# Attention, tanh layer and expert layer in one kernel: operands laid out turned by the host, 32x32 block turns on VectorE in place of TensorE turns, another small-value formula for the tanh

## The edit

The host lays out x twice (rows, and turned: head dimension on partitions), the state turned, the weights in the order in which they are loaded. The kernel loads the turned forms, so stages f = 7 to 9 are gone. The scores S^T (now at f = 9) are copied by ScalarE and turned by VectorE as 32x32 blocks (`max_states`); since 32 states are one block, that is all that the softmax over states needs. The finished weights are turned back the same way (`turn_back`). `second_product` swaps its operands for t < 8, so that x2^T comes out, which the gate reads as it is; VectorE turns 32x32 blocks of it to rows for the store (`make_rows`), whose columns are permuted, and the host permutes the rows of w1 to match. The small-h formula takes a tanh and a square on ScalarE and one operation less on VectorE. Everything else around these is moved to fit: loads, waits, buffers, `keep_clock` counts. The diff, cut to its core:

```diff
@@ SP's queue
+            def load_xT(b):
+                for i in range(2):
+                    sp.dma_start(xT[:, 2 * i:2 * i + 2, :], x_cols[b, :, 2 * i:2 * i + 2, :]).then_inc(xT_loaded, 16)
+            def store_rows(t):
+                sp.wait_ge(rows_made, t + 1)
+                for q in range(P // Q):
+                    sp.dma_start(x2_dram[t * T:t * T + S, P * q:P * (q + 1)].rearrange("(b l) m -> l b m", l=Q),
+                                 x2_rows[Q * q:Q * (q + 1), :, :]).then_inc(x2_stored, 16)
-            load_x(0)
+            load_xT(0)
             load_win(0)
             load_wout(0)
             load_win(1)
             load_wout(1)
             load_win(2)
+            load_x(0)
+            sp.wait_ge(scores_done, 1)
+            load_wout(2)
             load_win(3)
-            load_wout(2)
-            sp.wait_ge(consts_made, 6)
-            sp.dma_start(wg[:, :, 0:E], w_gate.rearrange("(k p) e -> p k e", p=P)).then_inc(gate_w_loaded, 16)
+            load_wout(3)
+            load_state(1)
+            sp.dma_start(wg[:, :, :, :], w_gate).then_inc(gate_w_loaded, 16)
...
             for t in range(1, B):
                 if t + 1 < B:
-                    sp.wait_ge(stage_done, STAGES * t + 1)
+                    sp.wait_ge(sums_done, t + 1)
+                    load_x(t + 1)
+                    sp.wait_ge(G_done, NB * t)
                     load_state(t + 1)
-                store_x2(t - 1)
+                store_rows(t - 1)
                 if t + 1 < B:
-                    sp.wait_ge(stage_done, STAGES * (t + 1))
-                    load_x(t + 1)
+                    sp.wait_ge(x2_stored, ROWS_16 * t)
+                    load_xT(t + 1)
@@ GpSimd, the loop over chunks
                 if t + 1 < B:
+                    if f == 10:
+                        shift(t + 1)
                     if f == 12:
-                        shift(t + 1)
-                    if f == 13:
                         normalize(t + 1)
@@ ScalarE
-                nc.scalar.activation(u[:, c % 2, 0:n], h, ACT.Square, scale=SQ ** 0.5).then_inc(v_made, 1)
-                nc.scalar.activation(th[:, c % 2, 0:n], h, ACT.Tanh)
+                nc.scalar.activation(u[:, c % 2, 0:n], h, ACT.Tanh, scale=INNER).then_inc(v_made, 1)
+                nc.scalar.activation(th[:, c % 2, 0:n], h, ACT.Tanh, scale=-1.0)
+                act.wait_ge(v_made, c + 1)
+                nc.scalar.activation(u[:, c % 2, 0:n], u[:, c % 2, 0:n], ACT.Square, scale=OUTER).then_inc(poly_made, 1)
                 nc.scalar.activation(big[:, c % 2, 0:n], h, ACT.Square, scale=0.5 ** 0.5 / SMALL).then_inc(big_made, 1)
...
                 if t > 0:
-                    if f in (4, 5):
-                        for i in range(2 * (f - 4), 2 * (f - 4) + 2):
-                            turn_copy(t - 1, i)
-                    if f == 6:
-                        logits_copy(t - 1, LT)
+                    if f == 5:
+                        logits_copy(t - 1, LT[t])
...
                 if t + 1 < B:
-                    if 7 <= f < 11:
-                        attn_stage(t + 1, f - 7)
+                    if f == 9:
+                        copy_scores(t + 1)
+                    elif f == 10:
+                        exp_states(t + 1)
                     elif f == 11:
                         exp_tokens(t + 1)
-                        attn_stage(t + 1, 4)
                     elif f == 12:
                         make_G_hi(t + 1, 0)
-                        exp_states(t + 1)
-                    elif f > 12:
-                        attn_stage(t + 1, f - 8)
+                    elif f == 13:
+                        copy_E2(t + 1)
+                    elif f == 14:
+                        make_A_hi(t + 1)
+                    elif f == 15:
+                        divide_sums(t + 1)
@@ VectorE
             def max_states(b):
+                dve.wait_ge(ST_copied, b + 1)
+                nc.vector.transpose(a, sp1[:]).then_inc(S_turned, 1)
                 a3 = a.rearrange("p (q n) -> p q n", n=NS)
-                dve.wait_ge(S1_copied, b)
+                dve.wait_ge(S_turned, b)
                 nc.vector.tensor_reduce(m1[:], a3, AX.X, ALU.max).then_inc(m1_made, 1)
+            def turn_back(b):
+                dve.wait_ge(a_ready, b)
+                dve.wait_ge(E2_turned, b + 1)
+                nc.vector.transpose(a_back, a).then_inc(a_back_made, 1)
+            def make_rows(t, ks):
+                for k in ks:
+                    dve.wait_ge(y_copied, C * t + k + 1)
...
+                    last = nc.vector.transpose(x2_rows[:, :, Q * k:Q * (k + 1)], x2T[:, k, :].rearrange("p (t l) -> p t l", l=Q))
...
-                nc.vector.scalar_tensor_tensor(uu, uu, LIN, uu, ALU.add, ALU.mult).then_inc(poly_made, 1)
-                nc.vector.scalar_tensor_tensor(uu, uu, 1.0, h, ALU.add, ALU.mult).then_inc(near_made, 1)
+                nc.vector.scalar_tensor_tensor(uu, uu, 1.0, h, ALU.subtract, ALU.mult).then_inc(near_made, 1)
...
+                    if f in (3, 4):
+                        make_rows(t - 1, (2 * f - 6, 2 * f - 5))
...
                 if t + 1 < B:
-                    if f == 10:
+                    if f == 9:
+                        max_states(t + 1)
+                    elif f == 10:
                         max_tokens(t + 1)
                     elif f == 11:
-                        max_states(t + 1)
+                        sum_states(t + 1)
                     elif f == 12:
                         make_G_lo(t + 1, 0)
-                        sum_states(t + 1)
                         sum_tokens(t + 1)
+                    elif f == 13:
+                        turn_back(t + 1)
                     elif f == 14:
                         make_A_lo(t + 1)
@@ TensorE
-                    for q, (l, r) in enumerate(((g_hi, wout_hi), (g_hi, wout_lo), (g_lo, wout_hi))):
-                        last = mm(y_bank(t, i), l[:, c % GR, ts], r[:, f, :], f == 0 and q == 0, f == FC - 1 and q == 2)
+                    for q, (w, g) in enumerate(((wout_hi, g_hi), (wout_hi, g_lo), (wout_lo, g_hi))):
+                        if t < B:
+                            l, r = w[:, f, part], g[:, c % GR, :]
+                        else:
+                            l, r = g[:, c % GR, part], w[:, f, :]
+                        last = mm(y_bank(t, i), l, r, f == 0 and q == 0, f == FC - 1 and q == 2)
...
                 if t + 1 < B:
-                    if 7 <= f < 12:
-                        attn_stage(t + 1, f - 7)
+                    if f == 9:
+                        if t == 0:
+                            pe.wait_ge(sread_copied, 1)
+                        else:
+                            pe.wait_ge(logits_made, t)
+                        scores(t + 1)
                     elif f == 12:
-                        pe.wait_ge(S1_copied, t + 1)
+                        pe.wait_ge(ST_copied, t + 2)
                         make_G(t + 1, 0)
-                    elif f > 12:
-                        attn_stage(t + 1, f - 8)
+                    elif f == 13:
+                        turn_E2(t + 1)
+                    elif f == 15:
+                        sum_x(t + 1)
...
-            pe.wait_ge(consts_made, 3)
-            keep_clock(2)
-            attn_stage(0, 0)
-            keep_clock(1)
-            attn_stage(0, 1)
-            attn_stage(0, 2)
-            attn_stage(0, 3)
-            keep_clock(1)
-            attn_stage(0, 4)
+            pe.wait_ge(consts_made, 2)
+            keep_clock(3)
+            scores(0)
+            keep_clock(4)
             pe.wait_ge(win_loaded[0], 16)
             make_G(0, 0)
-            keep_clock(9)
-            attn_stage(0, 6)
-            pe.wait_ge(consts_made, 8)
+            keep_clock(12)
+            pe.wait_ge(consts_made, 5)
             pe.wait_ge(gate_w_loaded, 16)
```

More of the change, by code:

```diff
@@ L49, in attention_moe_kernel @@
     RING = 4
-    STAGING = 3
     EW = 4 * K * FE
@@ L126, in attention_moe_kernel @@
         blank = sread_buf[:, 0:2 * TW].bitcast(I32)
+        zeros = sread_buf[:, 768:1024]
         xg = [Araw[:, 3072:3584], Araw[:, 3584:4096]]
+        LT = [Araw[:, 2048 * ((t + 1) % 2):2048 * ((t + 1) % 2) + 512] for t in range(B + 1)]
         LT_last = sread_buf[:, 0:256]
@@ L342, in width @@
             return S if t < B else SR
-        def stages_done(b, st):
-            return STAGES * b + (11 - st if b == 0 and st in (5, 6) else st) + 1
         def y_bank(t, i):
@@ L381, in _ @@
-            load_x(0)
+                before_it = [m for m in range(n) if STAGED_IN[m] == STAGED_IN[n]]
+                if before_it:
+                    wait_split(sp, before_it[-1])
+                sp.dma_start(staging[STAGED_IN[n]], w_out[n, :, :]).then_inc(wraw_loaded[n], 16)
+            load_xT(0)
             load_win(0)
@@ L633, in exp_tokens, with make_A_hi, divide_sums @@
+            def make_A_hi(b):
+                act.wait_ge(a_back_made, b)
```

(51 more changed lines are left out.)

462 lines of the change are left out of this document (179 added, 283 removed).

## What the kernel has to compute

```python
def attn(x, state):                      # both reads go out, tokens first
    a  = softmax(scale * x @ state.T);  xread = a  @ state
    a2 = softmax(scale * state @ x.T);  sread = a2 @ x
    return concatenate([xread, sread], axis=2)
def moe(x, w_in, w_out):                 # 4608 rows, 512 -> 2048 -> 512
    h = x @ w_in
    return (h - tanh(h)) @ w_out
def moe2(x, w_gate, w1, w2):             # 8 experts, 512 -> 1024 -> 512
    idx = argmax(x @ w_gate)             # one expert for a row
    return gate_w * (relu(x @ w1[idx]) @ w2[idx])
```

## The kernel as it stood

| | us |
|---|---|
| median of three executions | 1239.67 |
| the profiled execution's own time | 1242.07 |
| its span | 1240.2 |
| TensorE busy, matmuls | 1204.5 (97%) |
| VectorE busy | 756.9 (61%) |
| ScalarE busy | 630.6 (51%) |
| GpSimd busy | 523.2 (42%) |

### Its profile

One profiled execution on the slowest core, in us unless ns is written; L12 is line 12 of the kernel. 1 busy time (PEld: TensorE's weight loads), 2 busy tenths in 40 slices (PEclk: granted clock), 3 DMA queues, 4 the chain that ended last, 5 costly groups with the idle time before them and its releaser, 6 DMA issues.

```text
span 1240.2 us, 20348 instructions
## 1 busy us (share of the span) xinstructions
PE 1204.5 (97%) x6718; PEld 955.4 (77%) x6719; DVE 756.9 (61%) x1047; ACT 630.6 (51%) x1089; POOL 523.2 (42%) x380
## 2 busy tenths in 40 slices
PE   6899999999999999999999999999999999999995
PEld 5677777777777777777777877888888888888884
DVE  3998788788887888878879678300232323291400
ACT  3666566566665665666654553333333333333332
POOL 3443243243343432433434154444555555554543
PEclk9999999999999999999999999999999999999998
DMA  8210303003002030040001114411333333362210
GB/s 252 70 53 9 63 1 69 3 1 69 3 21 51 1 68 4 1 69 1 35 1 68 69 53 145 148 37 51 102 117 102 111 104 109 109 209 77 89 42 32
DMA packets 75006, 81.22 MB, mean 65 GB/s; under 512 B 52159, under 2 KB 52159, under 8 KB 73922
## 3 DMA queue, kind: packets, MB, share of 16 engines
q1 hardware_dynamic: 55570, 60.26, 17.2%
q0 software_dynamic: 7568, 20.03, 4.8%
q10 hardware_dynamic: 11808, 0.15, 0.5%
HBM read 61.70 MB, written 20.02 MB: 66 GB/s over the span
## 4 chain that ended last, share of the span: by engine, by line
PE 81%; DVE 7%; POOL 5%; ACT 3%; issue 3%; DMA 0%; DVEq 0%; ACTq 0%; POOLq 0%
PE ps L1156 73%; PE ps L1461 2%; POOL g_lo L573 2%; POOL xx L503 1%; POOL xx L498 1%; PE ps L1178 1%; PE ps L1273 1%; PE ps L1251 1%; DVE W L997 1%; DVE u L1012 1%; DVE W L999 1%; ACT th L665 1%; DVE u L1005 1%; ACT big L666 1%; PE ps L1220 1%
## 5 line engine op out<-in xcount | busy, mean ns | idle before, releaser
L1156 PE MATMUL ps<-W,A 128*128 (+1 forms) x1872 | 446.9, 394 | 3.2 <-DVE W L999 1.8
L1156 PEld LDWEIGHTS ps<-W,A 128*128 128x128 f32 x1872 | 345.5, 188 | 73.5 <-issue 4.8
L573 POOL TENSOR_TENSOR g_lo<-u,g_hi 128x512 fp32r<-128x512 f32 (+1 forms) x144 | 184.9, 1284 | 433.6 <-ACT g_hi L672 413.8
L1156 PE MATMUL ps<-wout,g_hi 128*128 128x512 f32 x1088 | 339.8, 393 | 0.2 <-POOL g_lo L573 0.2
L1156 PEld LDWEIGHTS ps<-wout,g_hi 128*128 128x128 f32 x1088 | 204.8, 188 | 43.8 <-POOL g_lo L573 0.7
L1156 PE MATMUL ps<-A,G 128*128 128x512 f32 x768 | 211.4, 411 | 7.3 <-DVE u L1014 5.1
L1156 PE MATMUL ps<-wout,g_lo 128*128 128x512 f32 x544 | 212.7, 391 | 0.0
L1012 DVE COPY_PREDICATED u<-big,th 128x512 f32<-128x512 uint8 (+1 forms) x144 | 181.8, 1263 | 22.6 <-DVE u L1009 22.3
L1156 PEld LDWEIGHTS ps<-A,G 128*128 128x128 f32 x768 | 136.3, 190 | 70.6 <-issue 39.3
L997 DVE CAST W<-xn 128x1024 fp32r<-128x1024 f32 x28 | 21.5, 767 | 267.5 <-PE ps L1156 267.2
L664 ACT ACTIVATE u<-ps 128x512 f32<-128x512 f32 (+1 forms) x144 | 82.6, 573 | 115.0 <-PE ps L1156 91.6
(11 more groups left out here) (191 smaller groups left out, 1216.5 us busy)
## 6 DMA issues: line engine op xcount, KB each, us to landing
xn<-in_moe_w SPq DMA_DIRECT2D x32, 512.0 KB
xn<-in_x SPq DMA_DIRECT2D x32, 256.0 KB
x_rows<-xx SPq DMA_DIRECT2D x8, 1024.0 KB
spare<-in_moe_w SPq DMA_DIRECT2D x16, 512.0 KB
sp<-in_moe_w SPq DMA_DIRECT2D x16, 512.0 KB
win<-in_moe_w_in SPq DMA_DIRECT2D x4, 1024.0 KB, 11.3
Araw<-in_moe_w_out SPq DMA_DIRECT2D x6, 512.0 KB, 4.5
spare<-in_moe_w_out SPq DMA_DIRECT2D x2, 512.0 KB, 8.1
```

The source lines that it names most:

```text
L573: nc.gpsimd.tensor_tensor(g_lo[:, c % GR, 0:n], u[:, c % 2, 0:n], g_hi[:, c % GR, 0:n], ALU.subtract).then_inc(g_lo_made, 1)
L1156: return nc.tensor.matmul(o, l, r, start=start, stop=stop)
```

## Timing with the edit

The edit saved 2.5% of the run time.

The changed kernel takes **1207.58 us** (median of four executions, 1206.30 to 1209.01) against 1239.95 us for the kernel before on the same chip (four executions, 1238.25 to 1240.76). The ratio is 0.9745, 95% interval 0.9733 to 0.9757. The forecast was 1211.0, with a range of 1196 to 1230.

What follows compares the result with a forecast made beforehand. TensorE, 97% busy, was taken to bound the kernel. Removed turns (-41.3 us), new stalls (+13.3) and the start (-0.4) summed to -28.4, from 1239.67 to 1211.3 us; range 1196 to 1230.

Steps and rivals of the forecast that it cites:

- A: The forecast case: TensorE stalls of 1 to 3.5 us a group, 1205 to 1222 us; chance 0.50.
- the walk: Engine queues followed over f = 8 to 14 of a group: stalls of 1.9 us in each of seven groups, 13.3 us.
- B: Rival: no new wait, TensorE's issue is all; 1194 to 1198 us, up to 1202 with small stalls; chance 0.22.
- Turns, 41.3 us: TensorE in the dense groups: 380 turns removed, 47.5 eights at 0.87 us each, 41.3 us less.
- The stall at f = 13 for g(11): TensorE wants g(11) at 21.5 us after ScalarE's start on f = 8, ready at 22.1: stall of 0.6 us.
- `turn_E2`, 1.3 us: TensorE reaches turn_E2 at 26.2 us, G's low part ends at 27.5: stall of 1.3 us a group.
- The chain itself: First tanh to near 2.1 us, exp_states starting with shift's end, chunk 11 some 3 us late, block turn 1.22 us.
- The start, -0.4 us: First product waits for gate weights, landing at 25.3 us: 0.4 us saved, bounds 4.3 saved and 2 lost.
- The expert phase, "nothing": Expert loop from about 757 us: taken as unchanged; a change in its length would show the prediction wrong.
- The formula: ScalarE's added operation per chunk: h to g goes from 4.8 to 5.3 us; L1005 was not on this path.
- C: Rival: block turns at twice the reduce (skill estimate 2.5 us), 1218 us, or a stall dropping the clock, 1229; chance 0.18.
- D: Rival: slower than before, VectorE's block turns at f = 9 and 13 taking 3.5 us or more; 1245 at 3.76; chance 0.07.

Runs made afterwards that it cites:

- e6_best_expert_f7: The changed kernel with best_expert called at f = 7 instead of f = 8: 1211.19 us, ratio 0.9781.
- e7_turns_back: The changed kernel with 16 unread turns of the identity a group given back to TensorE, at f = 7 and 8: 1221.93 us, ratio 0.9865.
- e9_both: The changed kernel with exp_states moved to f = 11 and best_expert to f = 7, nothing else: 1194.09 us, ratio 0.9642.
- e4_old_formula: The changed kernel with the old small-h formula (square on ScalarE, polynomial on VectorE): 1230.29 us, ratio 0.9933.

## Afterwards

### Why the prediction was right, and where its steps were off

- **Right, the sum and its shape**: 28.4 us less were forecast and 32.4 came; A, stalls of 1 to 3.5 us a group, is what happened: between the changed kernel and the one without its stalls lie 1.7 us a group (77.72 to 76.03), where the walk had 1.9. The middle groups are 4.6 us shorter than before (82.30 to 77.72), 3.8 forecast and under the 5 that would have meant B. That the sum came as near as it did is partly luck, since it has errors of both signs, below. TensorE still bounds most of a group; what stops it comes from VectorE's queue and from `shift`.
- **Turns, 41.3 us, too small.** The step of a chunk falls by 0.90 to 0.94 us for eight turns, not by the 0.87 that TensorE is busy with them. 47.5 eights at 0.92 are 43.7. A whole middle group without its stalls is 6.27 us shorter for its 6.5 eights, 0.96 each; part of that is 0.10 to 0.13 us less in each of the steps with the scores, with the first G and with the sum over x, which no experiment explains.
- **The stall at f = 13 for g(11), misplaced.** It came at f = 12 for g(10). The step that failed is VectorE's: I let `best_expert` end at 7.4 and near(9) start at 7.5 after chunk 8; near(9) started at 308.83, 8.5 after ScalarE's start on chunk 8 (300.33). `best_expert` took 3.2 us (305.61 to 308.83) instead of the 2.1 of the earlier trace rows, 1.69 of them L980's three small additions beside GpSimd's g_lo. Then L1032 of chunk 10 took 1.96. My walk had not tested g(10) against TensorE at all, since f = 12 looked early enough. What I forecast at f = 13, 0.6 us for chunk 11, is there as soon as the earlier stall is taken away: 1.05 in e6_best_expert_f7, 0.89 in e7_turns_back. In e6_best_expert_f7 the walk can be laid beside the trace: `shift` ends 15.9 us after ScalarE's start on chunk 8 (15.8 forecast), g(11) at 22.3 (22.1), and TensorE is ready for it at 21.3 (21.5).
- **`turn_E2`, 1.3 us**, measured 0.62. G's low part is ready 26.9 us after ScalarE's start on chunk 8 (27.5 forecast), since `shift` took 1.92 us and not 2.35, and TensorE comes at 26.4 (26.2 forecast). With `shift` at 2.38, in e6_best_expert_f7, the wait is 1.00. As a step of TensorE the 0.62 cost 0.80.
- **The chain itself was as walked**: plain chunks 4.1 us; ScalarE's first tanh to near 2.13 us (300.33 to 302.46), 2.1 forecast; `exp_states` with the end of `shift`; chunk 11 some 3 us late; block turn 1.23 us, 1.22 forecast.
- **The start, -0.4 us, wrong in sign**: +0.95. SP's queue issued the gate weights at 14.57, where the earlier trace rows has 13.70, and they landed 12.2 us later, near 26.8; I had 25.3. It is that queue's order: with the load moved up the first product starts 4.1 us earlier, at 22.69.
- **The expert phase, "nothing"**: 1.7 us shorter (from the first matmul of W with A, at 709.22, to the end of the span 497.0 us; before, from 741.53, 498.7). I had named a change there as a sign of being wrong, and it is one: all ten kernels with the changed layout have 495.4 to 497.2 us, the two with the old one 498.7 and 498.9. What makes the difference was not tested.
- **The spans by stretch.** Of the 34.0 us between the two spans, the start gives -0.95, the stretch from the first product to the product of f = 2 in group 1 gives 3.8, six groups give 26.8 (4.46 each), the rest of the dense part 2.7 and the expert phase 1.7. The rest of the dense part has 32 turns less, which at 0.92 for eight would be 3.7. I had no stall there; the 1.8 us of waiting for `best_expert` in group 7 is the step that I missed.
- **The formula** had no term of its own beyond 0.5 us of latency. It is worth 23 us beside the rest of the change, of a gain of 32: without it VectorE's load, and the clock that falls with the longer waits, give most of the turns back.
- **Rivals.** B needed no stall: it takes the two edits of e9_both to get there, at 1194. C's rule, in the Trainium skill, VectorE: DVE Perf Modes, The three transpose paths, would make a block turn of 1024 columns 2.5 us as an estimate from its 311 ns for 128x128 in bf16. The trace disagrees for this case: 1.23 us for 128x1024 in f32, 0.15 us for each 128x128 of it; no run has a turn of 128x128 alone. C's consequence was sized right: with two turns the time was 1217.9. C's other half, a stall that drops the clock for 1.6 us, did not come in the changed kernel's groups, but it did, with 1.66 us, in e4_old_formula. D would have needed turns of 3.5 us.

### What to carry to other kernels

When an engine at 97% is relieved, look for the queue that ends next, and for the one behind that: two stalls a chunk apart hide each other, so that removing either measures as nothing or as a loss while removing both gives them all. A change of two parts should be costed as a pair: the formula that spares VectorE an operation cost 4 us in the kernel with TensorE's turns and gained 23 in the one without. And a wait can cost more than it lasts, when the clock falls behind it: look at the granted clock before a loss is put down to the waits alone. And one load that the first product needs should stand in its queue by when it is needed, not by its size.
